# A retention, mixer and MLP kernel: when the chunks of q, k, v and the token weights are loaded, and where the last x stands in its round

**Profile.** How to read it: one execution, slowest core, us unless ns; L and a number is a source line. 1 busy time by engine, 2 the same in 40 slices (tenths; PEclk the granted TensorE clock), 3 DMA queues, 4 the chain that set the end, 5 groups by cost and what they waited for, 6 DMA issues and landing times.

```text
span 420.5 us, 8642 instructions
## 1 busy us (share of the span) xinstructions
PE 410.0 (98%) x3598; PEld 390.0 (93%) x3598; DVE 292.1 (69%) x422; ACT 179.7 (43%) x273; POOL 141.8 (34%) x128
## 2 busy tenths in 40 slices
PE   8959999999999999999999999999999999999997
PEld 4648888799999999999989999999999999999996
DVE  2656887689989997234433995666446899999941
ACT  1345666644445556212121267134336733355500
POOL 2545795410120003999260018199350100000000
PEclk9998999999999999999999999999999999999999
DMA  8776771775396112001110330001022965520121
GB/s 300 284 268 217 270 299 51 140 141 158 114 188 195 56 51 91 11 0 51 50 51 0 151 150 0 2 0 51 0 76 98 338 167 131 95 75 20 56 84 67
DMA packets 12485, 47.84 MB, mean 114 GB/s; under 512 B 1184, under 2 KB 3360, under 8 KB 10656
## 3 DMA queue, kind: packets, MB, share of 16 engines
q1 hardware_dynamic: 9632, 34.21, 22.1%
q0 software_dynamic: 2672, 12.98, 14.2%
q10 hardware_dynamic: 144, 0.11, 0.1%
HBM read 41.00 MB, written 6.29 MB: 112 GB/s over the span
## 4 chain that ended last, share of the span: by engine, by line
PE 93%; issue 2%; DVE 2%; ACT 1%; DMA 1%; POOL 1%; SPq 0%; ACTq 0%; DVEq 0%; POOLq 0%
PE ps L1281 85%; PE ps L1359 1%; PE ps L1318 1%; DMA qkv_in<-qkv 1%; PE ps L1476 1%; PE ps L1374 1%; PE ps L1336 1%; PE ps L1300 1%; ACT x_hi L696 0%; DVE w_sq L909 0%; DVE turn L962 0%; DVE ps L959 0%; ACT fold L709 0%; POOL x_lo L593 0%; POOL k_dec L579 0%
## 5 line engine op out<-in xcount | busy, mean ns | idle before, releaser
L1281 PE MATMUL ps<-tw,zs 128*128 128x384 f32 x504 | 88.1, 335 | 0.0
L1281 PEld LDWEIGHTS ps<-tw,zs 128*128 128x128 f32 x504 | 87.3, 188 | 0.1
L1281 PE MATMUL ps<-h_ops_c,w_even 128*128 128x384 f32 x288 | 50.6, 334 | 0.0
L1281 PEld LDWEIGHTS ps<-h_ops_c,w_even 128*128 128x128 f32 x288 | 50.0, 188 | 0.0
L1281 PE MATMUL ps<-u_a,w 128*128 128x384 f32 x210 | 39.9, 334 | 0.0
L1281 PE MATMUL ps<-u_b,w 128*128 128x384 f32 x210 | 39.9, 334 | 0.0
L727 ACT ACTIVATE zs<-z 128x768 fp32r<-128x768 f32 x28 | 23.5, 844 | 32.8 <-PE ps L1281 19.8
L1281 PEld LDWEIGHTS ps<-u_a,w 128*128 128x128 f32 x210 | 36.7, 188 | 0.0
L1281 PEld LDWEIGHTS ps<-u_b,w 128*128 128x128 f32 x210 | 36.7, 188 | 0.0
L1281 PE MATMUL ps<-ut,w_sq 128*128 128x384 f32 x192 | 35.5, 338 | 0.0
L1281 PE MATMUL ps<-w_sq,x_hi 128*128 128x512 f32 x96 | 32.3, 419 | 2.8 <-issue 1.8
(11 more groups left out here) (143 smaller groups left out, 778.0 us busy)
## 6 DMA issues: line engine op xcount, KB each, us to landing
qkv_in<-qkv SPq DMA_DIRECT2D x11, 1024.0 KB, 5.9
raw<-tok POOLq DMA_DIRECT2D x6, 1152.0 KB, 9.2
stage<-weights SPq DMA_DIRECT2D x11, 512.0 KB, 3.3
w_raw<-ch POOLq DMA_DIRECT2D x6, 768.0 KB, 7.0
cols_out<-res SPq DMA_DIRECT2D x2, 1536.0 KB, 5.2
total<-cols_out SPq DMA_DIRECT2D x4, 768.0 KB, 11.2
cols_out<-total SPq DMA_DIRECT2D x16, 192.0 KB, 1.8
raw<-tok SPq DMA_DIRECT2D x6, 384.0 KB, 6.6
```

Source lines behind the costliest of these rows:

```text
L1281: mm = pe.matmul(dst, left(l), right(r), start=first and n == 0, stop=last and n == 2, skip_group_check=True)
```

**Starting point.**

- median of 3 runs: 421.41 us (421.33 to 423.6)
- the profiled execution's own time: 422.64 us
- its span in the profile: 420.5 us
- busy: PE, DVE, ACT, POOL: 410.0, 292.1, 179.7, 141.8 us
- chain that ended last: PE, issue, DMA: 93%, 2%, 1%
- loads of a chunk: issues, size, median time to landing: 11, 1024 KB, 5.9 us
- loads of a token third: issues, size, median time to landing: 6, 384 KB, 6.6 us
- DMA queue for instructions: 29 packets, 0.48 MB

**Task.**

```python
for t in range(S):                                   # B=2, H=8, S=768, D=64
    state = gamma[None, :, None, None] * state + np.einsum('bhd,bhe->bhde', k[:, :, t], v[:, :, t])
    y[:, :, t] = scale * np.einsum('bhd,bhde->bhe', q[:, :, t], state)
# x: y with the heads side by side, (B, S, 512)
theta = x @ w_theta
zr, zi = x * np.cos(theta), x * np.sin(theta)
y = np.einsum('ts,bsd->btd', w_tok_r, zr) + np.einsum('ts,bsd->btd', w_tok_i, zi)
u = x + y
x = u + np.maximum(u @ w_ch, 0.0)
xt = x.transpose(0, 2, 1)
h = np.maximum(xt @ w_tok1, 0.0) @ w_tok2
u = x + h.transpose(0, 2, 1)
return u + np.maximum(u @ w_ch1, 0.0) @ w_ch2
```

**Change tried.** Each chunk load from chunk 2 on waits until the chunk ahead has landed; chunk 2 no longer waits for the first half of the theta weights, nor chunk 3 for their split. The six thirds are issued behind chunks 6 to 11, each after a theta has been computed, and the load behind them (tok[1]) after the loop. The splits of the thirds stand one round later on ScalarE and GpSimd. In the round of the last chunk VectorE scales x before it reduces an angle, and ScalarE takes the high part of x before the cosine; TensorE does two of the six blocks of mix(1) before the last transpose of x.

```diff
             for g in range(2, NG):
                 if g == 2:
-                    sp.wait_ge(theta_in[0], 16)
-                elif g == 3:
-                    sp.wait_ge(theta_lo, 2)
+                    sp.wait_ge(chunk_in[0], 16)
+                else:
+                    sp.wait_ge(chunk_in[(g - 1) % NQ], 16 * ((g - 1) // NQ + 1))
                 load_chunk(g)
-                if 3 <= g < 9:
-                    load_third(g - 3)
-                if g == NG - 2:
-                    sp.wait_ge(tok_lo, 3)
-                    sp.dma_start(raw[:, 1, :], tok[1]).then_inc(w12_in1, 16)
+                if g >= 6:
+                    sp.wait_ge(theta_ready, g - 3)
+                    load_third(g - 6)
+            sp.wait_ge(tok_lo, 3)
+            sp.wait_ge(theta_ready, NG - 3)
+            sp.dma_start(raw[:, 1, :], tok[1]).then_inc(w12_in1, 16)
...
             for g in range(NG):            # GpSimd
-                if 4 <= g < 10:
-                    token_low(1 - (g - 4) // 3, (g - 4) % 3)
+                if 5 <= g < 11:
+                    token_low(1 - (g - 5) // 3, (g - 5) % 3)
...
             for g in range(NG + 2):        # ScalarE
+                if g == NG - 1:
+                    x_high(g)
                 if g >= 2:
                     cosine(g - 2)
-                if g < NG:
+                if g < NG - 1:
                     x_high(g)
...
-                if 3 <= g < 9:
-                    token_high(1 - (g - 3) // 3, (g - 3) % 3)
+                if 4 <= g < 10:
+                    token_high(1 - (g - 4) // 3, (g - 4) % 3)
...
             for g in range(2, NG + 2):     # VectorE
+                if g == NG - 1:
+                    finish_x(g)
                 reduce_angle(g - 2)
                 if g + 1 < NG:
                     weigh(g + 1)
-                if g < NG:
                     finish_x(g)
-                if g + 1 < NG:
                     advance_inner(g + 1)
                     advance_outer(g + 1)
...
             mix(0, range(0, 2))            # TensorE
             turn_x(NG - 2)
             mix(0, range(2, QB))
+            mix(1, range(0, 2))
             turn_x(NG - 1)
-            for s in range(1, STEPS):
+            mix(1, range(2, QB))
+            for s in range(2, STEPS):
                 mix(s)
```

**Estimate beforehand.** TensorE, busy without a break from about 87 us, passes earlier savings to the end in full: 5.8 us early plus 0.7 us for the last x, 6.5 us; less about a fifth, 5.2 us, giving 416.2 us, range 414.4 to 420.3.

**Effect.** Change in run time: -0.84%.

The changed kernel took 418.89 us (median of 18 runs, 417.4 to 421.38) against 422.75 us for the kernel before beside it (18 runs, 420.99 to 427.15): ratio 0.9916, 95% interval 0.9893 to 0.994. The profiled execution took 421.04 us with a span of 418.9 us, so it is one of the longer ones of the changed kernel; a second profile, of an execution that is typical by its time (419.17 us, span 417.0 us), is read beside it. One profiled execution further down, of the kernel with chunk waits for chunks 2 to 5 alone, was disturbed (424.64 us, 3.8 us above all its other runs) and its trace is left out of the comparisons.

The account below looks back on a forecast made before the run.

Parts of the forecast that it names:

- the early part: Stretch 20 to 30 us and the theta at 32.13 us: both TensorE gaps and the slow theta go, 5.8 us.
- the two waits without a releaser: TensorE gaps before a theta matmul (1.8 us) and inside a carried_in (2.5 us), taken for instructions arriving late behind data.
- three thirds that leave the stretch: Stretch 20 to 30 us, DMA share 0.88: the change takes three token thirds (1.2 MB) out of it.
- at most one chunk under way: Chunk loads in the stretch 20 to 30 us: the change lets at most one chunk travel at a time.
- the slow theta behind them: Theta at 32.13 us, after the longer gap: 4.30 us where the same twelve matmuls later take 2.76, 1.54 us lost.
- The last round: Last x first in its round: its split ends over 1 us earlier, removing TensorE's 0.7 us wait for it.
- expected to land in time: Later token thirds: should land before ACT reaches them, the last of them narrowly.
- The way to slower: Chunk 2 delays first theta, chunks waiting for each other hold recurrence back, gaps merely moved: 424 us; slower by over 0.5%: 0.07.

**Why the prediction was right, and which term was too large.**

**The outcome and its main cause.** The kernel became faster by 3.9 us (422.75 to 418.89 us). Of this 1.0 us comes from the reordered last round, and the larger part, 2.4 to 4.05 us by three comparisons, from the early rounds: there TensorE no longer stands for 2.5 us at 29 us while its next instructions come late. With one chunk load under way at a time, and the thirds of the token weights later, the DMA packet with these instructions is seen 3.4 us earlier (at 25.5 instead of 29.0 us). The forecast was 416.2 us with a range of 414.4 to 420.3; the direction and the place were right, the size of the early part and half of the reason were not.

**What it is made of.** From the tenth transpose of x to the end the traces show 343.7 us in the six kernels and executions that have the reordered last round and 344.7 to 344.8 us in the four that don't. For the early part: 3.9 less 1.0 is 2.9 us; on another chip the changed kernel took 418.97 us against 422.35 us before, 3.4 less 1.0 is 2.4 us; and without the reordered round the kernel took 419.85 us against 423.9 us, 4.05 us. The waits between chunks gave 1.5 us when put in alone (421.57 against 423.07 us), and taking them out of the changed kernel cost 1.75 us (418.97 to 420.72 us). The later thirds are less certain: 1.1 us when moved alone (421.98 against 423.07 us, not told apart from no change), and 0.6 and 2.6 us by what is left when the last round's 1.0 us is taken from the gain without waits between chunks on two chips (422.35 to 420.72 us; 423.9 to 420.3 us).

**The stops are late instructions: right.** I had read the two waits without a releaser as instructions that come late. Between the two stops lie 125 matmuls and 125 weight loads, and in every trace that has the second stop it lies at the same place, behind the seventh of the sixteen matmul records in the second carried_in of chunk 3: 2.49 us in the kernel before and with the last round reordered alone, 2.75 us with the thirds moved alone, 2.99 and 2.85 us in two runs without chunk waits. The DMA queue for instructions moves packets of 16 KB (29 packets, 0.48 MB), one for every 248 of TensorE's 7196 recorded matmuls and weight loads, and one of them begins 2.15 to 2.44 us before each of these stops ends. The Trainium skill says of this, in "Runtime: NRT & Kernel Launch", section "Instruction fetch mechanics", that instructions are refilled in blocks of 256 through a DMA queue of their own and that crossing a block is mostly hidden. The 250 records between the stops fit such a block, and "mostly" fits too: two of the 29 packets before the change were followed by a stop, but these two cost 4.27 us.

**What makes them late: half right.** The prediction named two things together, three thirds that leave the stretch and at most one chunk under way, and did not price them apart; before the experiments I put the stops on the weight of data, and so on the thirds. With the thirds alone moved, the data from 20 to 30 us fell from 329 to 214 GB/s and the stop remained at 2.75 us. What counts is when the packet is seen. The table gives the time from TensorE's start on the block before (the theta matmul where the first stop had been) to the packet for the next one, and the number of executions whose mean granted clock was 0.999 or 1.000:

| kernel | chunks | thirds | start of block to packet (us) | stop at 29 us | wait for keys just before | executions at full clock |
|---|---|---|---|---|---|---|
| before | overlap | early | 3.8 | 2.49 | none | 12 of 65 |
| last round reordered alone | overlap | early | 3.5 | 2.49 | none | 1 of 12 |
| thirds moved alone | overlap | late | 4.1 | 2.75 | none | 6 of 12 |
| changed, without chunk waits (two traces) | overlap | late | 4.2, 4.0 | 2.99, 2.85 | none | 9 of 18 |
| chunk waits alone | in turn | early | 2.9 | none | 2.4 | 7 of 12 |
| changed, first three thirds loaded twice | in turn | early and late | 3.0 | none | 2.2 | 9 of 12 |
| changed (longer, typical execution) | in turn | late | 1.7, 1.8 | 0.2, none | 0.2, 2.2 | 22 of 24 |
| changed, without the reordered last round | in turn | late | 1.8 | none | 0.9 | 6 of 7 |

For the kernel before and the one with the chunk waits alone, the row with the start on the block (from the chain of work; from the timeline):

```profile
25.20 1.55 PE ps L1281 x6
```

```profile
23.57 0.67 PE L1281 MATMUL ps<-w_sq,x_hi 128*128 128x512 f32 x2
```

The waits between chunks bring the packet earlier in either case; the later thirds do so only on top of them, by 1.2 us. That the thirds do no harm with the chunks in turn can't be read from the missing stop. With the chunk waits alone the packet begins at 26.5 us, and the block would be usable at about 28.6 us (an estimate: 2.15 us later, the least that any of the stops shows). TensorE came to the place at 29.6 us, but only after waiting 2.4 us for keys; without that wait a stop of some 1.4 us would have been left. The clock, too, was kept more often with either half of the change, and nearly always with both. A full clock does not mean that no stop occurred: the trace with the thirds alone has both.

In the kernel before, the packet is seen in the quarter microsecond from 28.75 us, among the last packets of a chunk and a third; of the view of the DMA queues for that time (packets, MB, share of 16 engines):

```profile
q1 hardware_dynamic: 21, 0.05, 45.8%
q8 instruction: 1, 0.02, 23.1%
```

In the changed kernel it is seen from 25.5 us, alone, just after chunk 4 has landed (25.46 us) and as chunk 5 is issued (25.48 us); the lines are those of the same view from 25.5 to 25.75 us:

```profile
DMA packets 1, 0.02 MB, mean 66 GB/s; under 512 B 0, under 2 KB 0, under 8 KB 0
...
q8 instruction: 1, 0.02, 33.9%
```

The packet at 22.75 us in the kernel before, ahead of the first stop, moved between data packets at full load, so that a packet waits for all the data ahead of it is not shown. In "DMA: Bandwidth & Descriptors", section "Queues, rings and completion order", the Trainium skill says that a DMA engine takes turns between the queues that have work, packet by packet. By that the block would have to wait for a packet of each other queue and not for a whole load; at 25.5 and 28.75 us the times look like the second, at 22.75 us they don't, and no run shows when a block was asked for; so the order inside a DMA engine stays open. Open is also what chunk 2 adds, which starts at 6.5 us instead of 10.8 in every kernel with the chunk waits.

**The size: 5.8 us for the early stretch, against 2.4 to 4.05 us measured.** This is the term that was too large. I had counted both stops (1.78 and 2.49 us) and the slow theta behind them (1.54 us) as gone in full. The price of the clock bears out: of the twelve executions without chunk waits on one chip, the six at full clock took 419.76 us and the other six 421.28 us (medians), 1.5 us apart (other differences between them are not ruled out), and the changed kernel kept the full clock in 22 of 24 executions. What the stops had cost did not come back in full, and the traces show new waits in their place. A chunk is now issued only when the one ahead has landed, so chunk 4 is the next to be late: in the typical execution TensorE waited 2.2 us for its decayed keys, with the chunk waits alone 2.4 us. This typical execution is one of the two that did not keep the clock: it was 0.91 and 0.92 in the two stretches from 20 to 40 us, where it had been 1.00 and 0.83, so its part at 1.2 GHz only came earlier, behind the new wait. In the two traces of the changed loads at full clock the early stretch won more, 3.4 us with and 4.4 us without the reordered last round up to the third transpose of x, but later rounds gave most of it back, as told below.

**The last round: right, a little larger.** The sum had 0.7 us for TensorE's wait for the low part of the last x (x_lo); from the tenth transpose on, 1.0 us was measured.

**Given back in some executions.** In the profiled execution at 421.04 us the third transpose came 3.4 us earlier than before (34.97 against 38.39 us) and the tenth only 0.6 us earlier (75.16 against 75.80): the rounds between took 40.2 us instead of 37.4, with 0.94 us of it in a stop at 67 us. The typical execution took 37.0 us for the same rounds. The stop is a late block again, so part of the lateness had moved and not gone: it lies 1742 recorded matmuls and weight loads (seven times 249) behind the place of the stop at 29 us, and a packet begins 2.4 us before it ends. The row of the stop, and of the view of the DMA queues from 65.5 to 65.75 us the line of the packet:

```profile
68.03 0.50 PE L1339 MATMUL ps<-prob,qkv_in 64*64 64x64 f32 x18 [0.94 <-issue]
```

```profile
q8 instruction: 1, 0.02, 24.0%
```

The trace of the changed loads without the reordered last round has this stop too, with 1.15 us at the same instruction, and 40.3 us for the same rounds. In these two traces ScalarE also waits for the thirds, 4.6 and 3.9 us in all, which the prediction had expected to land in time; the typical execution has no such wait. In the longer execution:

```profile
ACT tw L687 <- DMA raw<-tok: 4.6, 4, 1.4
```

Whether this held TensorE up, and where the rest of the 2.8 us went, is not shown.

**The way to slower** that I had named, chunks holding back the recurrence with the stops merely moved, did occur in part, as the waits for the keys of chunk 4 or 5 (2.2 us in the typical execution) and as the stop at 67 us (0.94 us in the longer one); both are less than the 4.3 us that the two stops had cost.

**What to carry to other kernels.**

When an engine stops inside a loop that holds no wait, count its instructions between such stops and look for the packets of the instruction queue: here the stops lay 250 records apart and ended 2.15 to 2.44 us after such a packet began. Let each large load wait for the one ahead in the stretch where that engine uses up instructions fastest; here fewer bytes alone left the stop (214 GB/s, 2.75 us), with the loads in turn the packet came 2.9 instead of 3.8 us after the engine's start on the block before, and with both 1.7 us. Before counting such a stop as won, look at who would wait next for the loads that now start later: here the keys of chunk 4 took back 2.2 us. And count over all executions what a single trace shows once: the clock was kept in 22 of 24 executions, while the trace of the typical one says that it was lost.

**What was not expected of the hardware.**

The last share of a chunk can trickle: in the longer execution chunk 5 took 7.02 us from its issue where chunks 3 and 4 had taken 4.83 and 4.68 us, with no other load under way; chunk 4 of the typical execution took 6.6 us (20.3 to 26.9). Whether the block of instructions that moves in between is the reason was not tried.
